# Later loads and later low parts for the first expert's weights in a fused attention and expert kernel

### What is the reference?

```python
for b in range(nb):                                   # blocks of 64; the kernel takes 128 tokens at a time
    intra = ((q_b @ k_b.T) * Dmask) @ v_b
    inter = (q_b * lam_pow) @ kv_state
    out_b = intra + inter
    kv_state = lam_block * kv_state + (k_b * rev_pow).T @ v_b
x = out                                               # (2, 768, 512)
logits = x @ w_gate
local_gate = sigmoid(x @ w_local)
# per token, in order: e = argmax(logits) if s == 0 or local_gate < 0.5, else the expert of the token before
out[s] = softmax(logits[s])[e] * (relu(x[s] @ w1[e]) @ w2[e])
# mixer, on y = out and y_prev = out shifted by one token
xk, xr = mu_k*y + (1-mu_k)*y_prev, mu_r*y + (1-mu_r)*y_prev
result = sigmoid(xr @ w_r) * (relu(xk @ w_k)**2 @ w_v)
```

### What was edited?

SP no longer issues two of expert 0's loads ahead of chunk 4; load k goes behind the load of chunk k+6 instead of that of chunk k+2, and loads 6 and 7 go behind chunk 11. ScalarE makes high part k in chunk k+4 (was k+2). VectorE makes low parts 0 to 5 in chunk k+5 (was k+3), and low parts 6 and 7 behind the computation of the plan. The output of the last chunk is made in bank psQ instead of psO, and so doesn't wait for the copy of the chunk before it. TensorE's wait for all low parts moves behind the transposes of the first tokens, and the second wait for the fetch behind four warming transposes.

```diff
+    LATER = 6
...
+        def o_bank(t):
+            return psO if t < NT - 1 else psQ
...
             def load_first(k):
                 (load_w2 if k % 2 else load_w1)(0, k // 2, raw0_in[k])

-            load_first(0)
-            load_first(1)
             for t in range(RING, NT):
...
                 load_kv(t)
-                if t - 2 < CH:
-                    load_first(t - 2)
+                if t - LATER in range(CH):
+                    load_first(t - LATER)
+            for k in range(NT - LATER, CH):
+                load_first(k)
             for k in range(CH):
                 sp.wait_ge(s["first_l"], k + 1)
                 (load_w2 if k % 2 else load_w1)(1, k // 2, raw_done(early_chunk(k)))
             for t in range(NT - HELD, NT):                      # unchanged
                 sp.wait_ge(s["keep_done"], FIRST + t + 1)
                 sp.dma_start(x_dram[t * P:(t + 1) * P, :], x_rows(t)).then_inc(s["x_stored"], 16)
...
-                act.activation(xT_of(t), by(psO[:, :], HP), ACT.Copy).then_inc(s["xT_done"], 1)
+                act.activation(xT_of(t), by(o_bank(t)[:, :], HP), ACT.Copy).then_inc(s["xT_done"], 1)
...
-                if t - 2 in range(CH):
-                    first_high(t - 2)
+                if t - 4 in range(CH):
+                    first_high(t - 4)
...
-                if t - 3 in range(CH):
-                    first_low(t - 3)
+                if t - 5 in range(CH - CH_LATE):
+                    first_low(t - 5)
...
             dve.tensor_scalar(unit_col[:, :], unit_e[:, :], 2.0, float(COLS - 2), ALU.mult, ALU.min).then_inc(s["plan_done"], 1)
+
+            for k in range(CH - CH_LATE, CH):
+                first_low(k)
...
-                if t >= 1:
+                if 1 <= t < NT - 1:
                     pe.wait_ge(s["xT_done"], t)
...
-                        mm = pe.matmul(psO[DH * a:DH * (a + 1), pair * P:(pair + 1) * P], ...
+                        mm = pe.matmul(o_bank(t)[DH * a:DH * (a + 1), pair * P:(pair + 1) * P], ...
...
                 for a in range(2):
-                    pe.wait_ge(x_in[a], 16)
                     if a == 1:
                         keep_warm(4, psQ)
+                    pe.wait_ge(x_in[a], 16)
...
-            pe.wait_ge(s["first_l"], CH)
             keep_warm(8, psQ)
             first_x_transposes()
+            pe.wait_ge(s["first_l"], CH)
```

More of the change, by code:

```diff
@@ L1025, in within_chunk @@
                         h = 2 * pair + a
-                        mm = pe.matmul(psO[DH * a:DH * (a + 1), pair * P:(pair + 1) * P], lhsT=kv_sb[t % RING][:, 1, h * DH:(h + 1) * DH],
+                        mm = pe.matmul(o_bank(t)[DH * a:DH * (a + 1), pair * P:(pair + 1) * P], lhsT=kv_sb[t % RING][:, 1, h * DH:(h + 1) * DH],
                                        rhs=AT[t % 2][:, a, pair, :], start=(pair == 0), stop=not has_state(t), skip_group_check=True)
@@ L1036, in from_state @@
                     for r in halves:
-                        mm = pe.matmul(psO[r, pair * P:(pair + 1) * P], lhsT=state[u % 2][:, pair, r], rhs=qsT[t % 2][:, pair, :],
+                        mm = pe.matmul(o_bank(t)[r, pair * P:(pair + 1) * P], lhsT=state[u % 2][:, pair, r], rhs=qsT[t % 2][:, pair, :],
                                        start=False, stop=True, skip_group_check=True)
```

### What does the profiler show before the change?

One profiled execution on the slowest core, in us unless ns is written; L12 is line 12 of the kernel. 1 busy time (PEld: TensorE's weight loads), 2 busy tenths in 40 slices (PEclk: granted clock), 3 DMA queues, 4 the chain that ended last, 5 costly groups with the idle time before them and its releaser, 6 DMA issues.

```text
span 450.7 us, 8632 instructions
## 1 busy us (share of the span) xinstructions
PE 427.2 (95%) x3105; PEld 385.6 (86%) x3105; DVE 256.8 (57%) x443; ACT 202.2 (45%) x339; POOL 83.3 (18%) x105
## 2 busy tenths in 40 slices
PE   7998978999999999999999938999999999999997
PEld 6988858989898989898989827988898899889985
DVE  7578985829292929384746546944546155434401
ACT  1556532563535444453536226863447144533300
POOL 5624503014141414141414110000000000000000
PEclk9999998999999999999999985999999999999999
DMA  8999961918374756656594027000100100000001
GB/s 314 397 410 409 404 248 51 306 42 317 150 276 192 255 212 215 252 208 257 167 372 164 25 81 247 0 1 25 47 1 0 47 23 0 23 23 23 0 25 47
DMA packets 27423, 70.47 MB, mean 156 GB/s; under 512 B 3136, under 2 KB 3136, under 8 KB 27392
## 3 DMA queue, kind: packets, MB, share of 16 engines
q1 hardware_dynamic: 23280, 59.25, 35.5%
q0 software_dynamic: 2816, 9.18, 5.5%
q10 hardware_dynamic: 1296, 1.60, 1.0%
HBM read 59.27 MB, written 10.75 MB: 155 GB/s over the span
## 4 chain that ended last, share of the span: by engine, by line
PE 85%; DMA 9%; DVE 3%; SPq 1%; issue 1%; ACT 0%; POOLq 0%; DVEq 0%; ACTq 0%
PE bank L1107 26%; PE bank L1109 26%; PE bank L1108 26%; DMA qk_sb<-in_qk_dram 8%; PE bank L1117 2%; PE bank L1184 1%; PE bank L999 1%; PE bank L982 1%; DMA keep<-y_dram 1%; PE bank L1026 1%; PE bank L1037 1%; DMA y_dram<-y_sb,y_slots 1%; DVE slot_col L796 1%; DVE slot_row L793 0%; PE bank L1013 0%
## 5 line engine op out<-in xcount | busy, mean ns | idle before, releaser
L853 DVE TENSOR_TENSOR wl<-raw,wh 128x1024 fp32r<-128x1024 f32 x64 | 73.4, 1219 | 1.9 <-ACT wh L526 1.9
L1107 PE MATMUL bank<-xh,wh 128*128 128x256 f32 x256 | 72.6, 284 | 0.7 <-DVE xl L867 0.7
L1109 PE MATMUL bank<-xh,wl 128*128 128x256 f32 x256 | 72.6, 284 | 0.0
L1108 PE MATMUL bank<-xl,wh 128*128 128x256 f32 x256 | 72.6, 284 | 0.0
L526 ACT ACTIVATE wh<-raw 128x1024 fp32r<-128x1024 f32 x64 | 61.7, 1054 | 2.1 <-issue 1.3
L1107 PE MATMUL bank<-wh,hh 128*128 128x512 f32 x128 | 50.7, 396 | 0.0
L1107 PEld LDWEIGHTS bank<-xh,wh 128*128 128x128 f32 x256 | 49.2, 192 | 1.2 <-DVE xl L867 1.0
L1108 PE MATMUL bank<-wl,hh 128*128 128x512 f32 x128 | 50.0, 391 | 0.0
L1109 PE MATMUL bank<-wh,hl 128*128 128x512 f32 x128 | 50.0, 390 | 0.0
L1108 PEld LDWEIGHTS bank<-xl,wh 128*128 128x128 f32 x256 | 49.2, 192 | 0.3
L1109 PEld LDWEIGHTS bank<-xh,wl 128*128 128x128 f32 x256 | 49.2, 192 | 0.0
(11 more groups left out here) (182 smaller groups left out, 806.1 us busy)
## 6 DMA issues: line engine op xcount, KB each, us to landing
raw<-in_w_dram SPq DMA_DIRECT2D x64, 512.0 KB, 6.9
qk_sb<-in_qk_dram SPq DMA_DIRECT2D x12, 512.0 KB, 12.8
kv_sb<-in_kv_dram SPq DMA_DIRECT2D x12, 512.0 KB, 11.3
keep<-y_dram SPq DMA_DIRECT2D x12, 256.0 KB, 5.4
out_dram<-o_sb SPq DMA_DIRECT2D x12, 256.0 KB, 2.0
raw<-in_w_k_dram SPq DMA_DIRECT2D x4, 512.0 KB, 9.6
raw<-in_w_v_dram SPq DMA_DIRECT2D x4, 512.0 KB, 7.5
x_dram<-keep ACTq DMA_DIRECT2D x6, 256.0 KB, 7.0
```

The costliest lines, as they stand in the source:

```text
L853: dve.tensor_tensor(parts[1 - p][1][:, c, :], raw[:, c, :], parts[1 - p][0][:, c, :].bitcast(F32), ALU.subtract).then_inc(s["part_l"], 1)
L1107: pe.matmul(ps, lhsT=a_high, rhs=b_high, start=start, stop=False)
L1108: pe.matmul(ps, lhsT=a_high, rhs=b_low, start=False, stop=False)
L1109: return pe.matmul(ps, lhsT=a_low, rhs=b_high, start=False, stop=stop)
```

### How long did it take before?

| what | value |
|---|---|
| median of 3 runs | 451.98 us |
| the profiled execution: its own time, its span | 452.46 us, 450.7 us |
| PE busy | 427.2 us (95%) |
| DVE busy | 256.8 us (57%) |
| ACT busy | 202.2 us (45%) |
| mean granted TensorE clock | 0.981 |
| data moved by DMA from 30 us to about 58 us | close to 400 GB/s |
| stores `x_dram<-kv_sb`, issue to landing | 2.1 us (median of 6) |
| fetch `x_tok<-x_dram,slots`, issue to landing | 3.4 us (median of 2) |

### What did the forecast say?

The sync engine's program order was taken to decide: stores behind late low parts delay the token fetch. 452.0 us before + 9.6 later expert work + 2.5 low clock = 464.1 us; predicted 464, range 459.5 to 467.5.

### Faster or slower?

The edit cost 2.4% of the run time.

The changed kernel takes 462.91 us (median of 4 runs, 460.38 to 464.07), against 452.05 us for the kernel before (median of 4, 451.94 to 452.31). The ratio is 1.0243, with a 95% interval of 1.0219 to 1.0267: slower by 10.9 us. The profiled execution took 462.57 us, with a span of 460.8 us and a mean granted clock of 0.966 (before: 452.46, 450.7 and 0.981).

A forecast was written before the change was run, and what follows sets the result against it.

The forecast's parts named there:

- The mechanism: Sync engine: six stores wait behind low parts 6 and 7, delaying the token fetch and all expert work by 9.6 us.
- The one way in which the forecast could have failed: Token fetch: stores do not hold it up, only the attention gain is left, about 449.7 us; chance of faster 0.02.
- The gain in the attention: TensorE up to the plan: fewer weight loads ahead and no wait for the output bank's copy take 2 us off.
- The stores: Sync engine after the late low parts: two weight loads and six stores need about 6.5 us, last landing about 78.5 us.
- The fetch: First expert's tokens: 5.2 us from slots to first transposes, carried over after the last store, giving about 83.7 us.
- The clock term: TensorE at the first expert products: a low clock after over 10 us of idling adds 2.5 us.

The follow-up runs named there:

- the four kernels of the experiments: Changed kernel with stores ahead (448.83 us), all low parts in the attention (451.70) or 108 warming transposes (462.45); kernel before with low parts 6 and 7 late (467.43).

### Why was the prediction right?

Forecast was a slower kernel, at 464 us with 459.5 to 467.5 as the range; measured were 462.91 us against 452.05, a ratio of 1.0243 (1.0219 to 1.0267). The mechanism came out as it was forecast. That the total came within 1.2 us of the forecast is in part luck, since several terms were off by 1 to 3 us and nearly cancelled.

**The main cause is the program order of the sync engine.** That engine stores the attention's last six chunks only after it has waited for all eight low parts of expert 0 (the remainders that VectorE makes of its weights, in eight pieces), because the loop that reloads each freed weight buffer stands first in its program. The change makes low parts 6 and 7 only behind the routing plan (68.67 to 71.01 us in the trace). So the stores, which were issued from 59.80 us on, are issued from 71.46 us on. The fetch of the first expert's tokens needs them: it had its slots at 66.3 us and started at 80.95 us. The first expert product starts at 87.75 us instead of 76.47, and TensorE, which from there on has only one long gap, of 8 us ahead of the mixer in both kernels, ends later by about as much. With the stores alone moved ahead of the waits for those two low parts, the same kernel took 448.83 us, 14.1 us less. With those two low parts alone made late in the kernel before, it took 467.43 us. The first shows the order to be the cause, the second that the late low parts suffice to set it off. The one way in which the forecast could have failed, that the stores don't hold up the fetch, was put at 449.7 us; that is about what the kernel takes once they are moved.

The Trainium skill (page "DMA: Bandwidth & Descriptors", section "Anatomy of one DMA — SWDGE (gpsimd) path") says that the DMA engines don't wait on semaphores, and that any semaphore wait happens on the issuing sequencer before dispatch. The trace agrees: DMA nearly lay still (2 GB/s between 60 and 70 us, where the kernel before moved 164) while six stores, whose data became ready between 57 and 62 us, stood in the program behind a wait of 16.1 us for a low part.

**The gain in the attention was right, and somewhat larger than said.** Taken were 2 us, from fewer weight loads ahead of the chunks' loads and a bank of its own for the last output. Measured were 2.66 us up to the slots. TensorE's waits for the chunks' loads fell from 3.2 us in total to 0.3, so all but a little of them went, where 2 us were counted. How the gain splits between the later loads and the bank wasn't tried. Freed of the blocked stores, the kernel keeps this gain whole (452.05 or 451.52 before, 448.83 with the stores ahead).

**The stores took longer than estimated.** Two loads and six stores (2.6 MB) were given 6.5 us at 400 GB/s, which put the last landing 6.6 us after the last low part. It came 9.7 us after (71.01 to 80.7 us). DMA moved 238 GB/s from 71 to 75 us, while the sync engine was still issuing (the six stores' issues spread over 4.96 us), then 391 GB/s from 75 to 79 us, and 51 GB/s from 79 to 81 us. The issuing at the start and the landing of the last store at the end were left out of the estimate. That the issuing held the rate down is read from the two happening together; no run tried it.

**The fetch was overestimated by 1.5 us.** 5.2 us were carried over from the kernel before, from the slots to the first transposes; from the last landing to them it took 3.7 us (80.71 to 84.43). But there the warming transposes ran until 73.9 us, and 0.9 us passed before the fetch was issued; the fetch itself, from issue to the first transposes, takes 3.48 us (80.95 to 84.43). So the stores came out 3.1 us longer, the fetch 1.5 us shorter, and the two low parts ended 0.9 us earlier than said (71.01 against 71.9). That left the first transposes at 84.43 us, where 83.7 was forecast.

**The clock term was too large for this kernel's trace.** In TensorE's 12.3 us of idle time the granted clock fell to 0.50, at 74.2 us, and it was back at 1.00 at about 87.9 us. Added were 2.5 us. From the first transposes to the first product it took 3.32 us, against 2.56 before, so 0.8 us. The term isn't always that small: in the kernel before with only the last two low parts made late, the same way took 4.07 us (0.48 us of it a wait for the second half of the tokens), and the products behind it 1.4 us more than before, together up to 2.9 us. With 100 more warming transposes in the gap the kernel took 462.45 us, no measurable difference. Some 1.2 us were given back where nothing had been changed: from VectorE's copy of the experts' last output to the mixer's later transposes the kernel before took 24.9 us in its trace (263.37 to 288.28) and the changed one 23.75 (274.74 to 298.49), and the four kernels of the experiments lie between 23.8 and 24.4. In the kernel before the clock stayed at 0.50 until 17.2 us after that copy, in the changed one until 14.5 us after it, and the loads of the mixer's rows landed 0.4 us sooner; none of this was forecast. By this the 11.28 us at the first product became 10.1 us at the end of the span.

### What carries over to other kernels?

An engine that only issues DMAs still runs its program in order, so a wait for one transfer's buffer holds up every transfer written behind it: here six stores whose data was ready by 62 us left from 71.46 us on. Before work is moved later on another engine, look at every wait for it on the issuing engines, and at what stands behind that wait in their programs. A stage that looks free (VectorE idled between the plan and the first tokens) is free only if nobody counts on its result in an unrelated place; here the same change, with the six stores written ahead of that wait, gains 2.7 us instead of losing 10.9.

### What did the runs show of the hardware?

After an idle gap of about the same length the low clock lasted differently: in the changed kernel (12.34 us idle) the full clock was back 3.5 us after TensorE's restart, in the kernel before with only the low parts late (12.24 us idle) it came back about 7.1 us after it, and the first products ran at half speed. The Trainium skill (page "TensorE: Matmul & The Clock Gate", section "What's actually happening") says of a kernel's start that the number of matmuls at the low clock is run-variable, since the monitor's window runs free of the kernel. The two traces fit that for the restart after a gap, though they are of two kernels; of no kernel here were two executions traced.

With the gap the runs of one kernel also spread more: 460.38 to 464.07 us with the change and 464.86 to 468.52 with only the low parts late, four runs each, against 451.94 to 452.31 for the kernel before beside the first of these. In both, the fastest of the four runs is the one with the highest mean granted clock: 0.973 at 460.38 us, where the others had 0.966 or 0.967, and 0.969 at 464.86 us, where the others had 0.960 to 0.963. But beside the experiments the kernel before spread by 2.3 us as well, so the gap isn't shown to be the only source of the spread.
